# One piece of attention per phase between the products of an MLP, and turned keys in the MLP's rotation of PSUM banks

**Trace summary.** The page is one execution under the profiler, slowest core; times in us unless marked ns, Lnnn a source line. Parts: engine busy times, 40 slices in busy tenths (PEclk is TensorE's granted clock), DMA queues, the critical chain, the costliest instruction groups (busy, mean ns, idle before and its releaser), DMA issues.

```text
span 700.7 us, 13094 instructions
## 1 busy us (share of the span) xinstructions
PE 691.8 (99%) x5507; PEld 662.2 (95%) x5507; DVE 408.9 (58%) x731; ACT 238.7 (34%) x436; POOL 82.4 (12%) x95
## 2 busy tenths in 40 slices
PE   8999999999999999999999999999999999999997
PEld 8988899999999999999999999999989999998997
DVE  7979956648556548556525233286563555556254
ACT  6557424425423415324304222273033205213310
POOL 1111000000000000000000312134032003203000
PEclk9999999999999999999999999999999999999999
DMA  8991111322112212110002304230130030001001
GB/s 246 288 274 51 55 56 56 120 66 87 59 55 56 89 55 90 55 42 7 30 1 80 113 1 168 75 96 1 36 100 1 1 118 19 1 29 39 1 1 70
DMA packets 28428, 48.84 MB, mean 70 GB/s; under 512 B 3040, under 2 KB 14528, under 8 KB 28368
## 3 DMA queue, kind: packets, MB, share of 16 engines
q1 hardware_dynamic: 25168, 43.27, 20.4%
q10 hardware_dynamic: 3200, 4.72, 1.9%
HBM read 38.54 MB, written 9.44 MB: 68 GB/s over the span
## 4 chain that ended last, share of the span: by engine, by line
PE 94%; DVE 3%; DMA 1%; issue 1%; ACT 0%; SPq 0%; DVEq 0%
PE ps_m L49 14%; PE ps_m L51 14%; PE ps_m L50 14%; PE psum L51 12%; PE psum L50 12%; PE psum L49 12%; PE ps_yu L809 5%; PE ps_sc L782 3%; PE ps_yu L831 1%; PE ps_m L704 1%; PE ps_m L762 1%; PE ps_sc L793 1%; PE ps_yu L693 1%; PE ps_m L809 1%; DMA v<-v_rows_dram 1%; PE ps_m L715 1%
## 5 line engine op out<-in xcount | busy, mean ns | idle before, releaser
L49 PE MATMUL ps_m<-hid_h,w_h 128*128 128x384 f32 x288 | 98.5, 342 | 1.1 <-DVE w_l L593 1.1
L49 PE MATMUL ps_m<-uT_h,w_h 128*128 128x384 f32 x288 | 98.2, 341 | 0.5 <-DVE w_l L593 0.5
L51 PE MATMUL ps_m<-hid_h,w_l 128*128 128x384 f32 x288 | 96.4, 335 | 0.0
L51 PE MATMUL ps_m<-uT_h,w_l 128*128 128x384 f32 x288 | 96.4, 335 | 0.0
L50 PE MATMUL ps_m<-uT_l,w_h 128*128 128x384 f32 x288 | 96.3, 334 | 0.0
L50 PE MATMUL ps_m<-hid_l,w_h 128*128 128x384 f32 x288 | 96.3, 334 | 0.0
L513 DVE SCALAR_TENSOR_TENSOR hid_l<-ps_m,hid_h 128x384 fp32r<-128x384 f32 x96 | 52.7, 555 | 58.4 <-ACT hid_h L43 58.4
L43 ACT ACTIVATE hid_h<-ps_m 128x384 fp32r<-128x384 f32 x96 | 46.7, 490 | 104.0 <-PE ps_m L51 103.9
L49 PE MATMUL psum<-w_sgT_h,vn_h 128*128 128x384 f32 x192 | 64.1, 334 | 0.0
L50 PE MATMUL psum<-w_sgT_l,vn_h 128*128 128x384 f32 x192 | 64.1, 334 | 0.0
L51 PE MATMUL psum<-w_sgT_h,vn_l 128*128 128x384 f32 x192 | 64.1, 334 | 0.0
(11 more groups left out here) (155 smaller groups left out, 1429.0 us busy)
## 6 DMA issues: line engine op xcount, KB each, us to landing
fkq<-fkq_dram SPq DMA_DIRECT2D x71, 224.0 KB, 3.2
v<-v_rows_dram SPq DMA_DIRECT2D x24, 256.0 KB, 4.0
w_raw<-moe_w_ch_dram SPq DMA_DIRECT2D x8, 576.0 KB, 7.3
x_dram<-stage ACTq DMA_DIRECT2D x8, 576.0 KB, 3.0
out_dram<-o_sb SPq DMA_DIRECT2D x24, 192.0 KB, 1.9
x_a<-x_dram SPq DMA_DIRECT2D x2, 1152.0 KB, 6.2
w_sgT_raw<-moe_w_sgT_dram SPq DMA_DIRECT2D x6, 384.0 KB, 5.4
x_b<-x_dram SPq DMA_DIRECT2D x2, 1152.0 KB, 7.4
```

The source lines that it names most:

```text
L49: nc.tensor.matmul(out, lh, rh, start=start, stop=False)
L51: return nc.tensor.matmul(out, ll, rh, start=False, stop=stop)
```

**Timings so far.**

| | kernel before |
|---|---|
| median of 3 runs | 702.47 us (702.18 to 704.59) |
| the profiled execution's own time | 702.42 us |
| its span | 700.7 us |
| TensorE busy | 691.8 us, 99% |
| VectorE busy | 408.9 us, 58% |
| ScalarE busy | 238.7 us, 34% |
| GpSimd busy | 82.4 us, 12% |
| granted TensorE clock | 1.00 |
| chain that ended last | PE 94%, DVE 3%, DMA 1%, issue 1% |

**Reference program.**

```python
f = 1.0 / (1.0 + np.exp(-f_logit))
for t in range(S):
    state = f[:, :, t, :, None] * state + np.einsum('bhd,bhe->bhde', k[:, :, t], v[:, :, t])
    y[:, :, t] = np.einsum('bhd,bhde->bhe', q[:, :, t], state)

# first MLP, on y as x of 4 x 768 x 384; U 768 x 32, V 32 x 768, w_ch1 384 x 1536
u = x + (xt @ U @ V).transpose(0, 2, 1)          # xt is x transposed
x = u + np.maximum(u @ w_ch1, 0.0) @ w_ch2

# second MLP, w_in 384 x 1024
h = gelu(x @ w_in); u, v = halves of h
v_s = einsum('ts,bsd->btd', w_sg, layernorm(v) * g_ln) + b_sg
out = x + (u * v_s) @ w_out
```

**Modification.** In a phase with c > 0, the outputs of the last chunk, its key by value, the keys of this chunk turned, x of the last chunk turned and this chunk's scores now come one after the other at the phase's start, and nothing of the attention is left between the two lots of MLP bundles, except that the last chunk of a batch (c = 5) still has its own outputs there. ScalarE's copies (`keep_xT`, `rows_of_kd`) and VectorE's `update_state` move with them. The turned keys of chunks 1 to 5 get a place of their own in the rotation of the four banks of `ps_m`, in place of a bank of the scores; which bank a group has, and what it waits for, is looked up in a list of all occupants in order. The second MLP's first groups wait for the last occupant of each bank.

```diff
--- before.py
+++ after.py
@@ -143,19 +143,39 @@
         def closes(item):
             return item[0] != "x2" or item[3] == KT // 3 - 1
 
+        def in_order_of_banks():
+            order = []
+            for b in range(B):
+                for c in range(NC):
+                    if c and b + 1 < B:
+                        order.append(("kd", (b + 1) * NC + c))
+                    if c == 0:
+                        order += [(b, g) for g in range(G_HID)]
+                    for item in sum(share(b, c), []):
+                        if (b, group(item)) not in order:
+                            order.append((b, group(item)))
+            return order
+
+        occupants = in_order_of_banks()
+
+        def bank_of(occupant):
+            return ps_m[:, occupants.index(occupant) % 4, :]
+
         def bank(b, item):
-            return ps_m[:, (b * GROUPS + group(item)) % 4, :]
-
-        def emptied(b, g):
-            if g < 0:
-                last = GROUPS + g
-                if last - G_HID - (TH - 1) * (KT + CT) < KT:
-                    return lo_done, b * LOS
-                return x2_added, b * TH * CT + g + 1
+            return bank_of((b, group(item)))
+
+        def released(occupant):
+            b, g = occupant
+            if b == "kd":
+                return kd_rows_done, g + 1
             if G_UT <= g < G_HID:
                 return uT_added, b * TH * CT + g - G_UT + 1
             return read(b, g)
 
+        def emptied(occupant):
+            place = occupants.index(occupant)
+            return released(occupants[place - 4]) if place >= 4 else (None, 0)
+
         def unless_first(engine, semaphore, count):
             if not (isinstance(count, int) and count <= 0):
                 engine.wait_ge(semaphore, count)
@@ -179,7 +199,7 @@
             return ps_m[:, 1:3, :] if n < NC and n % 2 else ps_sc
 
         def kd_rows_bank(n):
-            bank = ps_m[:, 0, :] if n < NC else ps_sc[:, 0, :] if n % NC else ps_yu[:, 0, :]
+            bank = ps_m[:, 0, :] if n < NC else bank_of(("kd", n)) if n % NC else ps_yu[:, 0, :]
             return bank[:, 0:HP * ROWS].rearrange("p (u k) -> p u k", u=HP)
 
         def pair_cols(hp):
@@ -436,6 +456,9 @@
                 n = a * NC + c
                 attending = a < B
                 before, behind = share(b, c)
+                if c and attending:
+                    keep_xT(n - 1)
+                    rows_of_kd(n)
                 if c == 0 or attending:
                     hi_of_x(n - 1)
                 if c == 0:
@@ -466,10 +489,8 @@
                         seed(n + 1)
                 if n == NC:
                     exp(n + 2)
-                if attending:
+                if attending and c == NC - 1:
                     keep_xT(n)
-                    if c < NC - 1:
-                        rows_of_kd(n + 1)
                 for i, item in enumerate(behind):
                     evacuate(b, item)
                     if a == 1:
@@ -640,6 +661,8 @@
                 attending = a < B
                 goes_on = attending and n + 1 < CHUNKS
                 before, behind = share(b, c)
+                if c and attending:
+                    update_state(n - 1)
                 if c == 0 or attending:
                     lo_of_x(n - 1)
                 if goes_on and n > NC:
@@ -672,8 +695,6 @@
                     decay_q(n + 1)
                 for i, item in enumerate(behind):
                     evacuate(b, item)
-                    if attending and i == 0:
-                        update_state(n)
                     if a == 1 and (c, len(before) + i) in PIECES:
                         lo_of_piece(PIECES[c, len(before) + i])
                 if (a, c) == (B, 1):
@@ -695,7 +716,7 @@
                 mm.then_inc(x_turned, 1)
 
             def mix_x(b):
-                unless_first(pe, *emptied(b, G_MIX - 4))
+                unless_first(pe, *emptied((b, G_MIX)))
                 if b == 0:
                     pe.wait_ge(w_lo, U_LO)
                 for n in range(NC):
@@ -708,7 +729,7 @@
             def spread_mixed(b, item):
                 _, th, i, _ = item
                 out = bank(b, item)[:, 0:NT]
-                unless_first(pe, *emptied(b, group(item) - 4))
+                unless_first(pe, *emptied((b, group(item))))
                 pe.wait_ge(*read(b, G_MIX))
                 if b == 0 and th == 0 and i == 0:
                     pe.wait_ge(w_lo, V_LO)
@@ -723,7 +744,7 @@
                     for item in items:
                         i = item[2]
                         if c == 0:
-                            pe.wait_ge(*emptied(b, group(item) - 4))
+                            pe.wait_ge(*emptied((b, group(item))))
                         if b == 0:
                             pe.wait_ge(piece_lo, 1)
                         mm = matmul_split(nc, bank(b, item)[:, 0:NT], [w[:, c, i * P:(i + 1) * P] for w in w1s],
@@ -735,7 +756,7 @@
                 kind, th, i, j = item
                 g = group(item)
                 if kind == "hid" or j == 0:
-                    pe.wait_ge(*emptied(b, g - 4))
+                    pe.wait_ge(*emptied((b, g)))
                 out = bank(b, item)[:, 0:NT]
                 new_weights = b == 0 and th == 0
                 if kind == "hid":
@@ -771,8 +792,6 @@
 
             def scores_of(n):
                 unless_first(pe, mask_done, n - 1 if n < NC else n)
-                if n >= NC:
-                    pe.wait_ge(kd_rows_done, n + 1 if n % NC else n)
                 pe.wait_ge(kd_done, n + 1)
                 pe.wait_ge(qd_done, n + 1)
                 for hp in range(HP):
@@ -784,11 +803,12 @@
 
             def turn_kd(n):
                 pe.wait_ge(kd_done, n + 1)
-                unless_first(pe, kd_rows_done, n)
-                if n >= NC:
-                    pe.wait_ge(mask_done, n)
-                    if n % NC == 0:
-                        pe.wait_ge(x_lo, n)
+                if n < NC:
+                    unless_first(pe, kd_rows_done, n)
+                elif n % NC:
+                    pe.wait_ge(*emptied(("kd", n)))
+                else:
+                    pe.wait_ge(x_lo, n)
                 for hp in range(HP):
                     mm = nc.tensor.transpose(kd_rows_bank(n)[:, hp, :], fkq[:, n % RING, 1, hp, :],
                                              ident[0:ROWS, 0:ROWS])
@@ -852,6 +872,9 @@
                 n = a * NC + c
                 attending = a < B
                 before, behind = share(b, c)
+                if c and attending:
+                    output_of(n - 1)
+                    turn_kd(n)
                 if c == 0 or attending:
                     turn_x(n - 1)
                 if c == 0:
@@ -875,10 +898,8 @@
                     mlp(b, item)
                     if n == NC and i == 0:
                         scores_of(n)
-                if attending:
+                if attending and c == NC - 1:
                     output_of(n)
-                    if c < NC - 1:
-                        turn_kd(n + 1)
                 for item in behind:
                     mlp(b, item)
 
@@ -897,7 +918,7 @@
         done = {
             "last_hid": (filled, (B - 1) * GROUPS + G_HID + (TH - 1) * (KT + CT) + KT),
             "x2": (x2_done, B * TH * CT),
-            "x2_added": x2_added,
+            "banks": [released([o for i, o in enumerate(occupants) if i % 4 == bank][-1]) for bank in range(4)],
             "flag": (max_done, 3),
         }
         return {"sync": sync, "gpsimd": gpsimd, "scalar": scalar, "vector": vector, "tensor": tensor}, done
@@ -1306,6 +1327,8 @@
                     elif not first:
                         pe.wait_ge(FREED[before[0]], b * COUNT[before[0]] - COUNT[before[0]] + before[1] + 1)
                     out_ps = psum[:, bank, :]
+                    if first and 4 <= g < BANKS:
+                        pe.wait_ge(*attended["banks"][g - 4])
                     if kind == "v":
                         if first and i == 0:
                             pe.wait_ge(w_lo, W_IN)
@@ -1313,15 +1336,11 @@
                             pe.wait_ge(x2_lo, b + 1)
                         if first and i == 2:
                             pe.wait_ge(*attended["flag"])
-                        if first and i == TT - 1:
-                            pe.wait_ge(attended["x2_added"], B * TH * CT - 2)
                         for c in range(CT):
                             mm = matmul_split(nc, out_ps[:, 0:FH],
                                               [x2[par][n][:, c, i * P:(i + 1) * P] for n in range(2)],
                                               [w[:, c, FH:F2] for w in w_ins], c == 0, c == CT - 1)
                     elif kind == "u":
-                        if first and i < 2:
-                            pe.wait_ge(attended["x2_added"], B * TH * CT - 1 + i)
                         for c in range(CT):
                             mm = matmul_split(nc, out_ps[:, 0:NT],
```

**Estimate beforehand.** TensorE was taken to bound the kernel; a 0.38 us wait less 0.10 us saved gives 0.28 us per phase, times 15 is 4.2, taken as 4.0 us slower: 706.4 us, range 703.2 to 708.2.

**Effect.** New time over old: 1.0087, so slower.

The changed kernel takes 709.28 us (median of 4, 708.65 to 709.69), the kernel before 702.45 us beside it: ratio 1.0087, 95% interval 1.0074 to 1.0100. It is 6.8 us slower.

What follows compares the result with a forecast made beforehand.

Steps and rivals of the forecast that it cites:

- TensorE bounds the phases: In the phases TensorE, busy 99% of the span, is almost never held up, so only its own order counts.
- The merge saves the return to the MLP and the entry: At the MLP's breaks: one entry (0.01 us) and one return (0.09 us) fewer, 0.10 us saved per phase.
- TensorE's stop for the copy: In the merged piece, x turned waits for ScalarE's copy to xT: 0.38 us after TensorE came free, per phase.
- The one row: Profile row before the change (265.06 to 265.21), taken as 0.15 us from a producer's end to TensorE's start.
- The sum of 15 equal phases: Chunks 1 to 5 of three batches: 0.28 us net per phase, 4.2 us in all, taken as 4.0.
- The banks' new order costs nothing: In the MLP's banks: turned keys are read within 1 us, their place wanted three MLP groups later; zero cost.
- The way to the other side: At the pieces' breaks: about 0.6 us each, wait half as long; 6 us back, 696.5 us; over 0.5% faster: 0.06.

Runs made afterwards that it cites:

- the first trace: The changed kernel's first profile, nothing edited against it; the kernel measured 709.28 us. A second trace of the same kernel came with 709.02 us.

**Why the kernel became slower, and by more than forecast.**

The main cause is a wait that the new order puts on TensorE in the middle of the attention's piece. Before the change MLP products lay between a chunk's outputs and the turn of its x, and ScalarE's 0.49 us copy of the outputs to `xT` ran beside them. In one piece only the turned keys lie between, 0.37 us of work; TensorE's start of x turned slips to 0.66 us after their start. With the scores (1.1 us) moved in front of x turned, and nothing else, the wait was gone, the phases fell by 4.8 us, from 396.92 to 392.13 us (392.49 us in the kernel before), and the kernel fell from 1.0095 to 1.0004 times the kernel before, from 709.02 to 703.51 us.

The forecast was 706.4 us, range 703.2 to 708.2; it is 709.28 us. Point by point:

- TensorE bounds the phases, and only its own order counts there: right. TensorE was busy 99% of the span before, and 15 merged pieces that each cost 0.26 us more account for 3.9 of the 4.5 us that the phases gained.
- The merge saves the return to the MLP and the entry, 0.10 us a phase: a little too much. Beyond the MLP's pitch of one product in 0.173 us a steady phase takes 4.37 us before (pieces of 2.54 and 1.51 us, and 0.31 us of entries and slower first products) and 4.62 us after (4.40 and 0.22). With the wait hidden it is 4.29 us, so breaking into the MLP once instead of twice is worth 0.07 us.
- TensorE's stop for the copy costs 0.38 us a phase: somewhat too much, by the kernel with the scores in front 0.30 us (pieces of 4.40 and 4.10 us) with 0.03 us more in the first MLP products. I had taken 0.15 us from a VectorE result to TensorE's start; behind ScalarE's copy it was 0.05 us (196.36 to 196.41). The one row was a poor source: in the first batch of the kernel before, the same VectorE result is followed by TensorE's start after 0.05 us too (52.42 to 52.47). Both terms were too large, and their errors nearly cancel, which is luck: the net is 0.26 us where I had 0.28 us.
- The sum of 15 equal phases, rounded down to 4.0 us, left out the first batch; the phases gained 4.5 us. The first batch's stretch grew by 1.9 us where the two other batches grew by 1.3 us each. The 0.6 us are one stop: with no attention left between the two lots, TensorE comes to a product before VectorE has the low parts of its weights, and starts it at 72.65 us, 0.72 us after the product ahead of it instead of 0.17 us, with the next one slower too. The kernel before starts that product at 73.39 us and does not wait. The kernel with the scores in front has the same stop. This is read from the traces and was not tried by itself.
- "The banks' new order costs nothing" is the step that failed, in a way that no wait in the phases shows. The rotation itself is free: with the old order and the new banks the phases took 392.47 us against 392.49. But with the turned keys out of the scores' bank some waits became needless, TensorE's program lost 21 wait instructions, and with that the last 16 KB packet of its instructions is fetched while the last store is under way instead of 1.5 us ahead of its issue. The store then lands after 3.2 to 3.9 us instead of 1.9, because 9 of its 144 packets start only when the instruction packet has ended. With 21 idle waits put back the changed kernel took 1.0062 times the kernel before instead of 1.0087 to 1.0095, and the new banks with the old order took 1.0000 instead of 1.0017. This second cause is 1.6 to 2.0 us in the changed kernel's traces, about a quarter of the 6.8 us, and it was in no term of the sum.
- The way to the other side, dearer breaks that make 15 phases give back 6 us, has no ground: the merged kernel without the wait gave back 0.4 us in the phases.

Every term of the sum stood between the first and the last product. 4.5 us in the phases alone, on 702.45 us, makes 707.0 us, inside the range, and with the 21 idle waits put back the kernel took 707.25 us; the late store takes it past 708.2 us.

The Trainium skill has on "Runtime: NRT & Kernel Launch", section "Instruction fetch mechanics", that instruction memories are refilled in 16 KiB blocks by a DMA queue of their own and that crossing a block is "mostly hidden". The traces agree on the block, a 16 KB packet on a queue of its own, and on "mostly": a dozen such packets run beside the second MLP of the kernel before, where TensorE waits for nothing, and one beside the last store cost 1.3 to 2.0 us. Its page "DMA: Bandwidth & Descriptors", section "Queues, rings and completion order", says that a transfer is split over several engines and that each counts the semaphore up only behind its own data; the traces agree: 15 of the last store's 16 completion signals come within 1.9 us and one at 3.2 to 3.9 us, behind its 9 late packets. That these are the share of one engine is my reading, as the packet records do not name the engine.

What stays open: whether the 0.8 us at the start of the first trace is more than chance (it did not come again), and how many instructions more or less bring the fetch to another place. The kernel with scores ahead of x turned was not run with the 21 waits; by its phases (392.13 us) and the end of before it would come out near the kernel before, not far ahead.

**What to carry to other kernels.**

When pieces of one engine's work are put together, look for a result that leaves the piece and comes back into it: here x was turned from a copy made by ScalarE, and the two steps had been apart only thanks to the products between them. Merge in an order in which independent work (the scores) covers the round trip, or don't merge. And a gain or loss of 1 to 2 us that no stage shows may sit at the end of the program, and waits added or taken away can put it there: compare, for both kernels, the time from the issue of the last store to the end of the span before looking for a reason elsewhere.

**What the runs showed of the hardware that I had not expected.**

- A 16 KB instruction packet that starts 0.6 to 0.9 us after the issue of the last store (192 KB) delays its landing from 1.9 us to 3.2 to 3.9 us, in four traces of four; one that starts 1.5 us ahead of it does not, in three of three. It holds up a sixteenth of the store, 9 of 144 packets, until it has ended. 21 wait instructions of 13,094 decide which it is.
- A break of the MLP's fp32r products by transposes and float32 products costs little: an entry to outputs 0.10 us over the pitch, the return 0.09 to 0.11 us, and going from one break to two in a phase 0.07 us.
- From the end of a ScalarE copy to the start of the TensorE product that waited for it pass 0.05 us in all 15 merged pieces. From a VectorE result it was 0.05 us at one place of the kernel before and 0.15 us at three others with the same two instructions; why they differ stays open.
